# Channel stage of an attention, RWKV and mixer kernel in 384-token blocks, three parts and written-out token loops

**Trace summary.** The page is one execution under the profiler, slowest core; times in us unless marked ns, Lnnn a source line. Parts: engine busy times, 40 slices in busy tenths (PEclk is TensorE's granted clock), DMA queues, the critical chain, the costliest instruction groups (busy, mean ns, idle before and its releaser), DMA issues.

```text
span 978.0 us, 19070 instructions
## 1 busy us (share of the span) xinstructions
PE 940.7 (96%) x6720; PEld 888.2 (91%) x6720; DVE 758.2 (78%) x1260; ACT 557.8 (57%) x1276; POOL 529.6 (54%) x575
## 2 busy tenths in 40 slices
PE   4999999999999989999999999999989999999998
PEld 3888888888888879899999999787989999999998
DVE  5888888888888869999999986354486775675675
ACT  3999999999999963544444453333334332323334
POOL 6787787787787426777777730012585540221122
PEclk9999999999999989999999999999999999999999
DMA  4233323332222102554554430552342286937303
GB/s 109 61 84 80 84 73 80 106 85 58 63 52 61 36 13 74 146 149 142 161 147 146 143 106 0 230 221 97 136 179 98 98 330 219 308 105 218 99 24 97
DMA packets 140778, 115.36 MB, mean 118 GB/s; under 512 B 66944, under 2 KB 123296, under 8 KB 140704
## 3 DMA queue, kind: packets, MB, share of 16 engines
q1 hardware_dynamic: 140416, 114.09, 37.0%
q10 hardware_dynamic: 288, 0.33, 0.1%
HBM read 71.05 MB, written 43.34 MB: 117 GB/s over the span
## 4 chain that ended last, share of the span: by engine, by line
PE 73%; ACT 16%; issue 5%; DVE 5%; DMA 0%; SPq 0%; DVEq 0%; ACTq 0%
PE psum L920 18%; PE psum L921 18%; PE psum L922 18%; ACT probs L1194 5%; PE psum L908 5%; PE psum L888 4%; PE psum L870 4%; ACT pT_hi L1207 3%; ACT pT_whole L1207 3%; PE psum L902 3%; ACT qT L1177 2%; PE psum L859 2%; ACT o_lo L1214 2%; PE psum L1008 1%; PE psum L1155 1%
## 5 line engine op out<-in xcount | busy, mean ns | idle before, releaser
L888 PE MATMUL psum<-ident,probs 128*128 128x128 f32 x800 | 121.5, 277 | 5.3 <-ACT pT_whole L1207 5.3
L1464 DVE TENSOR_REDUCE neg_max<-psum 128x1 f32<-128x576 f32 (+1 forms) x160 | 119.8, 749 | 6.4 <-PE psum L870 4.9
L1194 ACT ACTIVATE probs<-psum,neg_max 128x576 f32<-128x576 f32 (+1 forms) x160 | 118.1, 738 | 6.3 <-DVE neg_max L1464 4.7
L813 POOL TENSOR_TENSOR xT<-xT,first 128x576 f32<-128x576 f32 x24 | 46.1, 1947 | 139.1 <-ACT first L1392 139.1
L888 PEld LDWEIGHTS psum<-ident,probs 128*128 128x128 f32 x800 | 96.1, 142 | 18.8 <-ACT pT_whole L1207 12.1
L870 PE MATMUL psum<-kT_hi,qT 128*128 128x288 f32 x320 | 102.2, 334 | 2.0 <-DVE kT_lo L1448 1.4
L920 PE MATMUL psum<-u_op,up_w 128*128 128x288 f32 x336 | 100.2, 298 | 3.9 <-DVE c L1656 1.8
L920 PE MATMUL psum<-h_op,down_w 128*128 128x288 f32 x336 | 99.6, 297 | 1.5 <-DVE xT L1704 1.5
L921 PE MATMUL psum<-h_op,down_w 128*128 128x288 f32 x336 | 99.6, 297 | 0.0
L921 PE MATMUL psum<-u_op,up_w 128*128 128x288 f32 x336 | 99.1, 295 | 0.0
L922 PE MATMUL psum<-u_op,up_w 128*128 128x288 f32 x336 | 98.9, 294 | 0.0
(11 more groups left out here) (165 smaller groups left out, 3019.4 us busy)
## 6 DMA issues: line engine op xcount, KB each, us to landing
u_kept<-u_op SPq DMA_DIRECT2D x28, 576.0 KB, 2.7
u_op<-u_kept SPq DMA_DIRECT2D x28, 576.0 KB, 4.7
up_w<-up_w_kept SPq DMA_DIRECT2D x14, 768.0 KB, 9.3
down_w<-down_w_kept SPq DMA_DIRECT2D x14, 768.0 KB, 9.8
raw_piece<-in_moe_w_ch_dram SPq DMA_DIRECT2D x96, 64.0 KB, 2.5
up_w_kept<-piece_hi SPq DMA_DIRECT2D x12, 448.0 KB, 2.8
up_w_kept<-piece_lo SPq DMA_DIRECT2D x12, 448.0 KB, 3.7
down_w_kept<-piece_hi SPq DMA_DIRECT2D x12, 448.0 KB, 2.8
```

The costliest lines, as they stand in the source:

```text
L813: g.tensor_tensor(x, x, first[:, 0:KP, :], ALU.add).then_inc(first_added, 1)
L888: ins = t.transpose(bank[:, at:at + P], probs[i][:, tile, at_key:at_key + P], ident[:, :])
L1194: a.activation(probs[i][0:m, tile, :].rearrange("p (x n) -> p x n", x=2), score_banks[(NT * kk + tile) % 2][0:m, :, 0:HALF], ACT.Exp, bias ...
L1464: d_.tensor_reduce(neg_max[0:m, at:at + 1], score_banks[at][0:m, :, 0:HALF], AX.XY, ALU.max, negate=True).then_inc(maxed, 1)
```

**Timings so far.**

- median of 3 runs: 979.78 us (978.55 to 979.89)
- profiled execution: time, span: 979.86 us, 978.0 us
- TensorE matmul busy: 940.7 us (96%), 6720 matmuls
- VectorE busy: 758.2 us (78%)
- ScalarE busy: 557.8 us (57%)
- GpSimd busy: 529.6 us (54%)
- DMA moved: 115.36 MB, 71.05 MB read and 43.34 MB written in DRAM
- chain that ended last: PE 73%, ACT 16%, issue 5%, DVE 5%

**Computes.**

```python
def _moe2_ref(x, w_tok1, w_tok2, w_ch1, w_ch2):     # x: 4 x 576 x 512
    xt = x.transpose(0, 2, 1)
    h = np.maximum(xt @ w_tok1, 0.0) @ w_tok2        # token stage: 576 -> 256 -> 576
    u = x + h.transpose(0, 2, 1)
    h2 = np.maximum(u @ w_ch1, 0.0) @ w_ch2          # channel stage: 512 -> 1536 -> 512
    return (u + h2).astype(np.float32)
```

**Modification.** The channel stage takes blocks of 384 tokens, so 3 groups of 768 tokens in place of 4 batches, and 3 parts in place of 2: 9 steps, in which each of the 14 products has 12 matmuls of 384 columns. `up` has banks 0 to 3 and `down` has banks 4 to 7. All `up` operands are made in a ring of three buffers (`u_prep`), stored, and loaded into a ring of five (`u_op`), also for part 0; the first group's are made while the token stage runs. The token loops are written out, the turns of batch 0 lie between the last products of the gated stage, and the later batches are turned from `xT` without the copy `xs`. The output of the last part is written to its own buffer `y` and turned in 18 tiles of 128 tokens.

```diff
-    PARTS = 2
+    BLK = 384
+    SEG = BLK // 2
+    GROUPS = B * S // (2 * BLK)
+    PARTS = 3
...
-    STEPS = PARTS * B
+    STEPS = PARTS * GROUPS
...
-    U_RING, H_RING = 4, 3
+    U_PREP, U_RING, H_RING = 3, 5, 3
...
-        def up_bank(i, q):
-
-            return FP if (q in (2, 3, 4)) != (i == 0) else 0
...
+        def up_bank(q):
+
+            return 2 if q in (2, 3, 4) else 0
+
+        def down_bank(q):
+            return 6 if q in (2, 3, 4) else 4
```

The queue that stores and loads the `up` operands (SyncE):

```diff
-            for b in range(B):
-                for q in range(PRODUCTS):
-                    keep_u(b, q)
...
+            for n in range(PRODUCTS):
+                keep_u(n)
+                if 0 < n <= U_RING:
+                    load_u(n - 1)
+            for n in range(U_RING, STEPS * PRODUCTS):
+                if n + 2 < KEEPS:
+                    keep_u(n + 2)
+                q, i = ring(n - U_RING, PRODUCTS)
...
+                load_u(n)
+                if i % GROUPS == GROUPS - 1 and i + 1 < STEPS:
+                    load_up_w(i // GROUPS + 1, q)
```

GpSimd makes all operands before its first addition:

```diff
-            for i in range(STEPS + 1):
-                if i < B:
-                    combine_u(i, 4)
-                    for q in range(4, PRODUCTS):
-                        rest_u(i, q)
-                if i + 1 < B:
-                    early_u(i + 1)
-                if i:
-                    for n in range(3):
-                        add_first(i - 1, n)
-                if i + 1 < B:
-                    rest_u(i + 1, 3)
+            for s in range(GROUPS):
+                rest_u(s, 0)
+                combine_u(s, 1)
...
+                for q in range(4, PRODUCTS):
+                    rest_u(s, q)
+            for j in range(STEPS):
+                for n in range(3):
+                    add_first(j, n)
```

TensorE:

```diff
-            def gated(c, first_f=0):
+            def gated(c, first_f=0, turning=False):
...
+                    if turning and d == 0:
+                        pe.wait_ge(r_exp, KD * (CHUNKS + 1))
+                        pe.wait_ge(x_gated, KD * 3)
+                        for n in range(FULL):
+                            turn_x(0, n)
+                if turning:
+                    turn_x(0, FULL)
...
-            with pe.Fori(0, B - 1) as b:
-                token(b, True)
-            token(B - 1, False)
...
+            for b in range(B):
+                token_1(b)
+                token(b, b + 1 < B)
+            for i in range(STEPS):
+                for q in range(PRODUCTS):
+                    up(i, q, i == STEPS - 1)
+                if i:
+                    for q in range(PRODUCTS):
+                        down(i - 1, q)
```

ScalarE, where the rounding of the operands stands between its other work:

```diff
+            round_u(0, 0)
+            round_u(0, 1)
+            for f in range(KT):
+                h1_part(2, f)
...
+            round_u(0, 5)
+            h1_part(3, 0)
+            round_u(0, 6)
+            h1_part(3, 1)
+            round_u(1, 0)
+            round_u(1, 1)
...
             for i in range(STEPS + 1):
                 if i < STEPS:
                     for p in range(FP):
                         up_first_copy(i, p)
-                if i < B:
-                    round_u(i, 4)
+                if i == 1:
+                    round_u(2, 1)
                 if i:
                     round_h(i - 1, 2)
                 if i < STEPS:
                     take_r11(i)
...
+                if i == 0:
+                    for q in range(2, 6):
+                        round_u(1, q)
+                if i == 1:
+                    for q in range(2, PRODUCTS):
+                        round_u(2, q)
                 if i:
                     for d in range(KP):
                         down_first_copy(i - 1, d)
...
                 if i < STEPS:
                     round_h(i, 0)
+                    if i == 0:
+                        round_u(1, 6)
+                        round_u(2, 0)
                     round_h(i, 1)
```

More of the change, by code:

```diff
@@ L148, in attention_rwkv_mixer @@
         down_w = r("down_w", [P, PRODUCTS, 2, WIDE], F32R)
[L149 to L160, removed]
+        u_prep = [r(f"u_prep{n}", [P, 2, KP, BLK], F32R) for n in range(U_PREP)]
+        u_t1, u_t2, u_t3 = (r(f"u_t{n}", [P, KP, BLK]) for n in (1, 2, 3))
+        u_op = [r(f"u_op{n}", [P, 2, KP, BLK], F32R) for n in range(2)]
+        r = Region(2 * FLOAT * PRODUCTS * 2 * WIDE, W_END)
+        y = [r(f"y{i}", [P, KD, 2 * BLK]) for i in range(2)]
+        staged = [r("staged0", [P, DM])]
         r = Region(W_END, TOKW_END)
@@ L172, in attention_rwkv_mixer @@
         piece_s = r("piece_s", [P, 4, P])
-        r = Region(TOKW_END, STAGE_END)
-        u_slots(2)
-        u_t2, staged_1 = u_combined("u_t2")
+        r = Region(TOKW_END, STAGE_END + 2 * KP * BLK * FLOAT)
+        u_op += [r(f"u_op{n}", [P, 2, KP, BLK], F32R) for n in range(2, U_RING)]
+        HIDDEN = r.at - base
         r = Region(GATED_W, END)
@@ L317, in attention_rwkv_mixer @@
         u_lo_ready = sem("u_lo_ready")
-        u_op_kept = [sem(f"u_op_kept{n}") for n in range(U_RING)]
+        u_op_kept = [sem(f"u_op_kept{n}") for n in range(U_PREP)]
         u_op_in = [sem(f"u_op_in{n}") for n in range(U_RING)]
@@ L389, in column, with pair_column, x_column, in_pairs @@
         def column(b, half, d):
[L391 to L396, removed]
-        def banks(at, n):
-            return psum[:, at:at + n, 0:HALF]
-        def up_bank(i, q):
-            return FP if (q in (2, 3, 4)) != (i == 0) else 0
[L405 to L420, removed]
+            return b * COLS + ((d * B + half // 2) * COLS + half % 2 * HALF)
+        def pair_column(p):
+            return column(p // KD, 0, p % KD) + 1
+        x_rows = xT[:, :].rearrange("p (d c) -> p d c", d=KD)
+        def x_column(token):
+            return token + token // S + 1
+        def in_pairs(x):
+            return x.rearrange("p t (s c) -> p t s c", s=2)
+        def x_block(n, k):
+            at = x_column(n * BLK)
+            step = x_column(n * BLK + SEG) - at
+            return in_pairs(x_rows[:, KP * k:KP * (k + 1), at:at + 2 * step])[:, :, :, 0:SEG]
+        def y_block(j, half, k):
+            return in_pairs(y[j % 2][:, KP * k:KP * (k + 1), half * BLK:(half + 1) * BLK])
+        def y_tile(m, d):
+            return y[m // PER % 2][:, d, m % PER * P:(m % PER + 1) * P]
+        def banks(at, n):
+            return psum[:, at:at + n, 0:BLK]
+        def up_bank(q):
+            return 2 if q in (2, 3, 4) else 0
+        def down_bank(q):
+            return 6 if q in (2, 3, 4) else 4
+        def turn_bank(m):
+            if m < PER:
+                return 6 + m % 2
+            return {TILES - 3: 0, TILES - 2: 1, TILES - 1: 3}.get(m, 2 + m % 2)
+        def x_bank(b, n):
+            return psum[:, n % (2 if b else FULL), :]
+        def ring(n, size):
+            return n % size, n // size
         def down_used(eng, j, q):
@@ L792, in combine_u @@
[L792 to L801 removed]
+                    pool.wait_ge(u_combined_ready, 4 * s + 2)
@@ L815, in early_u @@
[L815 to L819, removed]
+                    if j < GROUPS:
+                        pool.wait_ge(u_lo_ready, PRODUCTS * (s + 1))
+                    else:
+                        pool.wait_ge(out12, j - GROUPS + 1)
+                half, k = ((1, 0), (1, 1), (0, 1))[n]
+                x = x_block(2 * s + half, k)
+                g.tensor_tensor(x, x, in_pairs(down_copy[:, :, :]), ALU.add).then_inc(first_added, 1)
@@ L990, in gated, with turn_x @@
                     ins.then_inc(v_ready, 1)
+                    if turning and d == 0:
[5 more added lines that the diff above has]
+                    turn_x(0, FULL)
+            def turn_x(b, n):
+                at = column(b, 0, 0) + 1 + min(n * P, S - P)
+                if b:
+                    pe.wait_ge(xn_lo_ready, b * NT + max(n - 1, 0))
+                elif n == FULL:
+                    pe.wait_ge(xn_lo_ready, 1)
+                for a in range(KD):
+                    ins = t.transpose(x_bank(b, n)[:, a * P:(a + 1) * P], xT[:, column(0, 0, a) + at:column(0, 0, a) + at + P], ident[:, :])
+                ins.then_inc(xn_turned, 1)
             gated(0, KD)
-            with pe.Fori(1, CHUNKS) as c:
+            with pe.Fori(1, CHUNKS - 1) as c:
                 gated(c)
-            def turn_x(b, n):
-                at = min(n * P, S - P)
-                if isinstance(b, int) and b == 0:
-                    x = [xT[:, column(b, 0, a) + 1 + at:column(b, 0, a) + 1 + at + P] for a in range(KD)]
-                else:
-                    if n == 0:
-                        pe.wait_ge(xs_ready, b)
-                    x = [xs[:, a, at:at + P] for a in range(KD)]
-                pe.wait_ge(xn_lo_ready, b * NT + (n + 1))
-                for a in range(KD):
-                    ins = t.transpose(psum[:, n % 2, a * P:(a + 1) * P], x[a], ident[:, :])
-                ins.then_inc(xn_turned, 1)
+            gated(CHUNKS - 1, turning=True)
             def token_1(b):
@@ new lines, in up @@
```

(144 more changed lines are left out.)

366 lines of the change are left out of this document (129 added, 237 removed).

**Estimate beforehand.** The prediction took TensorE to bound both stages, without idle time in the steady channel stage. Its terms summed as 979.8 - 1 - 6 - 2 - 2.5 + 6 + 2 = 976.3 us; likeliest 976 us, range 964 to 987 us.

**Outcome.** Run time went up by 1.5%.

The changed kernel took 994.13 us (median of 4, 993.68 to 996.02) against 979.84 us for the kernel before beside it: ratio 1.0153, with a 95% interval of 1.0135 to 1.017. It is slower by about 14 us, where 976 us was forecast, with a range up to 987 us.

What follows compares the result with a forecast made beforehand.

Steps and rivals of the forecast that it cites:

- matmuls of 384 columns in place of 288: Channel stage: same number of columns in fewer, larger matmuls at the same 0.46 ns a column; only 1 us gained.
- turns of batch 0: Turns removed from the path: five tiles leave about 8 us, 2 to 3 us of transposes remain; 6 us gained.
- token loops written out: Token stage: written-out loops, together with turning without the copy, gain 2 us.
- turns of the output: Output: 72 turns replace 96, at 0.109 us each; 2.5 us gained.
- first steps of the channel stage: First two steps: operands through DRAM, GpSimd's 23 us a group and queued copies stall 13 us, before about 7; costs 6 us.
- later steps (seven, and the last half step): Later channel steps: half as many output additions again, and less time to hide them in 12-matmul products; costs 2 us.
- The slower side of the forecast: ScalarE, held by group 2's rounding, delays first-product copies (`up` step 1, `down` step 0): stalls 20 us, 984 us; slower overall 0.29.

**Why the prediction was wrong.**

The changed kernel took 994.1 us against 979.8 us, and 976 us had been forecast, with a range of 964 to 987 us. The main cause is the channel stage, which lost 19.4 us, in two ways. The first is its first steps: their 63.1 us hold work for 44.4 us, so TensorE lost 18.7 us there, where the kernel before lost 6.4 us. The second is the steps behind them: each of seven steps lost 1.0 to 2.2 us that the kernel before did not lose, 10.7 us in sum, because VectorE, held up by GpSimd's additions, was late for TensorE. With both repaired, and the rest of the change kept, the kernel took 976.7 us.

In microseconds of time added (+) or taken away (-), the forecast's terms and what the two traces show:

| term | forecast | measured |
|---|---|---|
| matmuls of 384 columns in place of 288 | -1 | -1.6 |
| turns of batch 0 | -6 | -1.5 |
| token loops written out | -2 | -3.3 |
| turns of the output | -2.5 | -2.6 |
| first steps of the channel stage | +6 | +12.3 |
| later steps (seven, and the last half step) | +2 | +11.5 |
| end of the output | 0 | -0.2 |
| sum | -3.5 | +14.6 |

The medians differ by 14.3 us. A step without waits is counted here with 29.6 us (nine in the changed kernel; measured with the additions put late) and 33.5 us (eight in the kernel before), and a turn of the output with 0.109 us.

**The later steps: the term that failed most.** The forecast allowed 2 us for half as many additions again and for shorter products, and gave no working for it. It was 11.5 us. A product of 12 matmuls lasts 2.1 us. In the down stage VectorE has to finish a low part (an operand less its rounded high part; 0.95 us alone, 1.9 to 2.2 us while GpSimd adds the first product), a whole addition (0.95 us) and a half addition (0.55 us) before the fourth product, and GpSimd's addition starts this chain only behind the first product and its copy. With 18 matmuls of 288 columns, 2.4 us, the same chain just fitted: in the kernel before, the half addition ended at 802.30 us and the last matmul of the third product started at 802.69 us. In the changed kernel it ended at 799.50 us, 1.0 us behind that point (798.49 us). The kernel with these additions cut to a sliver took 984.1 us; with the same additions put behind the down stage in six of the nine steps it took 986.6 us. All of this could be read before: the low part beside GpSimd's additions already took 1.77 us against 1.05 us in the kernel before, but the forecast asked only whether TensorE was idle, and not by how little it was not.

**The stalls of the first steps: mechanism right, size wrong.** The forecast named the operands' trip through DRAM, GpSimd's 11 operations a group, and ScalarE's copies queued behind the rounding, and put 13 us on them, 6 more than before. They took 18.7 us, 12.3 more. GpSimd's operations were not the miss: 20.7 us a group, where 23 us had been reckoned. Two things were left out. ScalarE rounds into three buffers and waits for a store of 768 KB to land (7.4 us in the median, with the DMA near 400 GB/s; 2.7 us for 576 KB in the kernel before) before it can go on to the copies. And the longest wait, of 5.4 us, is followed by matmuls at the 1.2 GHz level, 0.32 us apart in place of 0.173. The slower side of the forecast named the waits for these very copies, at 20 us of stalls and 984 us; all slower outcomes together had been given a chance of 0.29. Reading the operands of part 0 where they were made, and copying ahead of the later rounding, took 10 us off, to 983.9 us; the first alone took 2 us off at most, the second alone added 31 us.

**The turns of batch 0: mis-sized.** They were reckoned at 8 us from 1.94 us a tile, and 6 us were put on moving them. From the last gated product to the first token product went only 4.9 us before, and 3.3 us after, with the 1.7 us of turns that moved counted, and about 1 us of wait stayed at the new place. The first token product started 1.5 us earlier. These figures are read from the two traces; undoing this part alone was tried and gave no answer.

**Written-out loops: the size was near, by another cause.** 2 us were forecast and the token stage gained 3.3 us. 2.6 us of it come from the zeroed tail, which turns a 64-row matmul into one of 128 rows (0.64 us in each of four batches); the kernel before with this alone took 976.0 us in place of 978.8 us. The rest is the first channel product, which no longer waits 0.6 us for a bank of PSUM. This line of the change was in the diff and not in the forecast.

**Larger matmuls: near, in part by luck.** 1 us was forecast, since the time per column was taken to be the same. It is not quite: within a product the matmuls start 0.133 us (288 columns), 0.173 us (384) and 0.227 us (512) apart, that is 0.46, 0.45 and 0.44 ns a column, so 504 fewer matmuls would give about 6.5 us (2016 x 0.133 against 1512 x 0.173). The 0.131 us of the forecast had 48 shorter turns among its 989 matmuls. About 5 of the 6.5 us are lost again in short pauses at some products, some 0.55 us a step even where no wait is named; why these stand there was not tested.

**What was right.** The output's 24 fewer turns at 0.109 us are 2.6 us, as forecast.

**What to carry to other kernels.**

Before work per step is made shorter and finer, write down for one step the chain of the helper engines that the next product waits for, with the durations that they have while they collide. "No idle time on TensorE" does not say how much slack is left: here 0.5 us of slack became up to 0.8 us of idle time, in every step. An in-order engine must not stand in wait for far-ahead work (a buffer whose store has to land, an operand that another engine has not made) ahead of near work. Where data goes through DRAM, the rounding has to run early: here reordering alone added 31 us, taking the trip away alone brought 2 us at most, and the two together 10 us. Put GpSimd's two-input operations where VectorE waits for TensorE: that alone returned 7.5 us here with the same work.

**What the runs showed of the hardware.**

- A matmul of 64 rows among ones of 128 rows cost about 0.32 us more than one of 128 rows padded with zeros (16.13 against 15.49 us for a batch with two of them).
- TensorE's start to start rose from 0.173 to 0.32 us for 384 columns behind a wait of 5.4 us, for 12 matmuls. With VectorE's additions of product 2 moved ahead of its other work, waits of 1.3 and 0.8 us in one step were followed by ten matmuls 0.32 us apart, and the granted clock was 0.94 from 740 to 800 us. It stayed at 1.00 there with the waits of up to 0.8 us of the changed kernel.
- VectorE's subtraction of two SBUF tiles, 768 elements a partition, took 0.95 us alone and 0.97 to 2.2 us beside GpSimd's additions, and it always ended 0.81 or 0.82 us behind the end of the addition that it had met (21 of 21; with 864 elements in the kernel before 0.91 or 0.92 us, 14 of 14). This is what waiting for the addition as a whole would give, not a shared pace. VectorE's addition with one input in PSUM took 0.95 us in both.
- GpSimd's additions of 768 elements took 1.5 to 1.9 us in the kernel with late additions and 1.8 to 2.6 us in the changed kernel, beside VectorE's subtractions.
- The start to start of matmuls within a product, at full granted clock, was 0.133, 0.173 and 0.227 us for 288, 384 and 512 columns. As an estimate from these three, that is 0.42 ns a column and 13 ns for each matmul.
